# Phi from two Relu activations on the scalar engine, and a new order of all queues in a fused attention and two-layer FFN kernel

### Which function is being tuned?

```python
scores = scale * q @ k.T, causal mask;  a = softmax(scores);  local = a @ v
phi(x) = where(x > 0, x, exp(x) - 1) + 1
q_p = phi(q)
mem_out = (q_p @ M_prev) / (q_p . z_prev + 1e-6)
attn = g * mem_out + (1 - g) * local          # g = sigmoid(beta) per head
x = attn as rows of (B*S, H*D)                 # 2304 x 512
x = elu(x @ w_in1) @ w_out1                    # d_ff = 2048
x = (h * relu6(h + 3) / 6) @ w_out2,  h = x @ w_in2
```

### What does the change do?

1. Phi: `cut_q` and `phi_line` go from POOL. ACT gets `negative_q` (phi_exp = Relu(-q)) and `positive_q` (phi = Relu(q)), and `exp_q` now takes exp with scale -1. `phi_sum` stays on POOL.
2. Loads: `load_nat` becomes `load_rows` (q rows and z, semaphore `rows_loaded`) and `load_v` (v and M, `v_loaded`). `spread_r` is cut into `send_r` and `spread_r`, with `load_qk` of the next columns between them.
3. The first three weight tiles are split by halves (`hi_half` on ACT in six periods, `lo_weights(n, x)` on POOL in six periods), where one whole tile was split in three periods.
4. PE: `first_rows` and `turn(C00)` now come before `scores(.., 4)`; `scores(.., 0)` comes before `times_v(.., 2)`; `times_v(.., 4)` before `times_v(.., 3)`. The rest of the cyclic order is the same, only cut at another place.
5. DVE: `sum_first` before `max_rows(4)`, `split_chunk(C3)` before `max_rows(1)`, `max_rows(0)` before `split_chunk(PHI)`. ACT: `positive_q` between `low_first` and the rounding of C00, `negative_q` between the second exponential of tile 2 and the rounding of PHI. POOL: `scale_q` and `phi_sum` first, `phi_by_z`, `round_vm`, `low_vm`, `factors` last.

The core of the diff (the renamed offsets in `nat` and the host side are left out):

```diff
             for g in range(3, PAIRS + 4):
                 if is_pair(g - 4):
-                    spread_r(g - 4)
...
+                    send_r(g - 4)
                 if is_pair(g - 1):
                     load_qk(g - 1)
-                    load_nat(g - 1)
+                if is_pair(g - 4):
+                    spread_r(g - 4)
+                if is_pair(g - 1):
+                    load_rows(g - 1)
+                    load_v(g - 1)
...
-            def cut_q(p):
...
-                pool.tensor_scalar(phi_exp[:, :, :], q, 0.0, 1.0, ALU.min, ALU.mult).then_inc(q_cut, 1)
-
-            def phi_line(p):
...
-                pool.tensor_scalar(phi[:, u], q, 0.0, 1.0, ALU.max, ALU.mult).then_inc(phi_line_done, 1)
...
-            for g in range(2, PAIRS + 2):
-                if is_pair(g - 3):
-                    phi_by_z(g - 3)
-                    round_vm(g - 3)
-                if is_pair(g - 2) and g >= 3:
-                    scale_q(g - 2)
-                if is_pair(g - 2):
-                    cut_q(g - 2)
-                    phi_line(g - 2)
-                if is_pair(g - 3):
-                    factors(g - 3)
-                    low_vm(g - 3)
-                if is_pair(g - 5):
-                    store_x(g - 5)
+            for g in range(1, PAIRS + 2):
+                if is_pair(g - 1) and g >= 2:
+                    scale_q(g - 1)
+                if is_pair(g - 2):
+                    phi_sum(g - 2)
                 if is_pair(g - 3):
                     scale_phi(g - 3)
+                if is_pair(g - 4):
+                    store_x(g - 4)
+                if g in (8, 10, 12):
+                    lo_weights((g - 8) // 2, 0)
+                if g in (9, 11, 13):
+                    lo_weights((g - 9) // 2, 1)
+                if is_pair(g - 2):
+                    phi_by_z(g - 2)
+                if is_pair(g - 1):
+                    round_vm(g - 1)
+                if is_pair(g - 2):
+                    low_vm(g - 2)
+                    factors(g - 2)
...
+            def negative_q(p):
+                u = p % 2
+                act.wait_ge(rows_loaded[u], 16 * (p // 2 + 1))
+                if p >= 1:
+                    act.wait_ge(phi_done, p)
+                q = nat[:, u, Q_AT:Q_AT + QT * P].rearrange("p (t c) -> p t c", t=QT)
+                act.activation(phi_exp[:, :, :], q, ACT.Relu, scale=-1.0).then_inc(q_negated, 1)
+
+            def positive_q(p):
+                u = p % 2
+                if p >= 2:
+                    act.wait_ge(turned[TAIL], p - 1)
+                q = nat[:, u, Q_AT:Q_AT + QT * P].rearrange("p (t c) -> p t c", t=QT)
+                act.activation(phi[:, u], q, ACT.Relu).then_inc(phi_line_done, 1)
+
             def exp_q(p):
-                act.wait_ge(q_cut, p + 1)
-                act.activation(phi_exp[:, :, :], phi_exp[:, :, :], ACT.Exp).then_inc(phi_exp_done, 1)
+                act.wait_ge(q_negated, p + 1)
+                act.activation(phi_exp[:, :, :], phi_exp[:, :, :], ACT.Exp, scale=-1.0).then_inc(phi_exp_done, 1)
```

More of the change, by code:

```diff
@@ L174, in build @@
     qk_loaded = [semaphore(f"qk_loaded{i}") for i in range(2)]
-    nat_loaded = [semaphore(f"nat_loaded{i}") for i in range(2)]
+    v_loaded = [semaphore(f"v_loaded{i}") for i in range(2)]
+    rows_loaded = [semaphore(f"rows_loaded{i}") for i in range(2)]
     beta_loaded = semaphore("beta_loaded")
@@ L279, in spread_r @@
                 sp.dma_start(r_dram[p % 2], r_turned[0:2 * FULL + 1, :]).then_inc(r_sent, 16)
+            def spread_r(p):
                 sp.wait_ge(r_sent, 16 * (p + 1))
@@ L289, in _ @@
             load_qk(0)
-            load_nat(0)
+            load_rows(0)
+            load_v(0)
             sp.dma_start(beta_sb[:, :], beta.to_broadcast([P, H])).then_inc(beta_loaded, 16)
             load_qk(1)
-            load_nat(1)
+            load_rows(1)
+            load_v(1)
             def load_weights(n):
@@ L642, in _ @@
                 if is_pair(g - 1):
+                    scores(g - 1, 4)
                     scores(g - 1, 3)
@@ L652, in _ @@
                     first_values(g - 2, 1)
-            last = PAIRS - 1
[L655 to L665, removed]
+                    turn(g - 2, C11)
+                    turn(g - 2, C2)
+                if is_pair(g - 1):
+                    scores(g - 1, 1)
+                if is_pair(g - 2):
+                    turn(g - 2, C3)
+                    times_v(g - 2, 1)
+                    turn(g - 2, PHI)
+                if is_pair(g - 1):
+                    scores(g - 1, 0)
+                if is_pair(g - 2):
+                    times_v(g - 2, 2)
+                    turn(g - 2, TAIL)
+                    times_v(g - 2, 4)
+                    times_v(g - 2, 3)
+            last = PAIRS - 1
             turn(last, G)
@@ L716, in hi_weights, with hi_half @@
                 act.activation(w[:, n % KF, 0], stage[:, n % STAGES], ACT.Copy).then_inc(w_hi_done, 1)
+            def hi_half(n, x):
+                if x == 0:
+                    act.wait_ge(w_loaded[n], 32)
+                hi = act.activation(w[:, n, 0, x], stage[:, n, x], ACT.Copy)
+                if x == 1:
+                    hi.then_inc(w_hi_done, 1)
             def exp_last(p):
@@ L820, in gate_exponents @@
                 act.activation(beta_exp[:, :], beta_sb[:, :], ACT.Exp, scale=-1.0).then_inc(gate_exp, 1)
[L822 to L825, removed]
+            for g in range(1, PAIRS + 2):
+                if is_pair(g - 3):
+                    exp_rows(g - 3, 0, 1)
+                    round_chunk(g - 3, G)
+                if is_pair(g - 4):
+                    low_rows(g - 4)
+                    low_first(g - 4)
+                if is_pair(g - 2):
+                    positive_q(g - 2)
+                if is_pair(g - 3):
+                    round_chunk(g - 3, C00)
+                if is_pair(g - 2):
+                    exp_q(g - 2)
+                    exp_last(g - 2)
+                if g == 2:
+                    gate_exponents()
+                if is_pair(g - 3):
+                    round_chunk(g - 3, C01)
+                    round_chunk(g - 3, C10)
                 if is_pair(g - 2):
@@ L840, in _ @@
                     exp_rows(g - 2, 2, 1)
+                if is_pair(g - 1):
+                    negative_q(g - 1)
+                if is_pair(g - 3):
+                    round_chunk(g - 3, PHI)
+                if is_pair(g - 2):
                     exp_rows(g - 2, 1, 0)
                 if is_pair(g - 3):
[L843 removed]
                     round_chunk(g - 3, TAIL)
                 if is_pair(g - 2):
+                    exp_rows(g - 2, 0, 0)
                     exp_rows(g - 2, 1, 1)
[L847 to L860, removed]
[L861 to L877 removed]
+                if 6 <= g < 6 + 2 * EARLY:
+                    hi_half((g - 6) // 2, (g - 6) % 2)
+            last = PAIRS - 1
             exp_rows(last, 0, 1)
@@ L1095, in _ @@
                     norms(g - 2)
+                    row_stats(g - 2)
+                    split_chunk(g - 2, G)
+                if is_pair(g - 3):
+                    sum_x(g - 3)
             last = PAIRS - 1
[L1098 to L1100 removed]
             sum_first(last - 1)
```

106 lines of the change are left out of this document (28 added, 78 removed).

### What does the profiler show before the change?

One profiled execution on the slowest core, in us unless ns is written; L12 is line 12 of the kernel. 1 busy time (PEld: TensorE's weight loads), 2 busy tenths in 40 slices (PEclk: granted clock), 3 DMA queues, 4 the chain that ended last, 5 costly groups with the idle time before them and its releaser, 6 DMA issues.

```text
span 1058.8 us, 15807 instructions
## 1 busy us (share of the span) xinstructions
PE 1031.7 (97%) x5792; PEld 924.2 (87%) x5792; DVE 656.0 (62%) x1322; ACT 300.4 (28%) x737; POOL 244.9 (23%) x268
## 2 busy tenths in 40 slices
PE   6998899999999999999999999999999999999998
PEld 3776666668999999999999999999999999999997
DVE  4887778788865454454544577756556565565654
ACT  4887668776321121121211334001010010100100
POOL 8999999995000000000000000000000000000000
PEclk8999899999999999999999999999999999999999
DMA  4543344321420000000000033000000000000000
GB/s 153 162 156 106 128 132 133 114 76 42 141 100 1 1 1 0 0 0 0 0 0 0 0 119 101 18 1 31 0 30 0 0 30 0 30 0 0 30 0 30
DMA packets 22008, 49.35 MB, mean 47 GB/s; under 512 B 5184, under 2 KB 5328, under 8 KB 21968
## 3 DMA queue, kind: packets, MB, share of 16 engines
q1 hardware_dynamic: 21968, 48.85, 13.9%
HBM read 44.04 MB, written 4.79 MB: 46 GB/s over the span
## 4 chain that ended last, share of the span: by engine, by line
PE 83%; POOL 11%; DVE 3%; issue 1%; ACT 1%; DMA 1%; POOLq 0%; SPq 0%; DVEq 0%
PE ps L587 38%; PE ps L600 19%; PE ps L608 19%; POOL phi_exp L405 2%; PE ps L473 2%; POOL phi L412 2%; POOL phi_z L378 1%; POOL phi L418 1%; PE ps L552 1%; POOL v_split L362 1%; PE ps L512 1%; POOL phi L398 1%; DVE x_all L1015 1%; POOL x_all L370 1%; POOL w L341 1%
## 5 line engine op out<-in xcount | busy, mean ns | idle before, releaser
L587 PE MATMUL ps<-x_hi,w 128*128 128x384 f32 x1536 | 391.2, 335 | 0.0
L587 PEld LDWEIGHTS ps<-x_hi,w 128*128 128x128 f32 x1536 | 279.3, 188 | 7.3
L587 PE MATMUL ps<-x_lo,w 128*128 128x384 f32 x768 | 257.7, 335 | 0.0
L600 PE MATMUL ps<-h_hi,w 128*128 128x384 f32 x768 | 194.9, 334 | 0.0
L608 PE MATMUL ps<-w,h_hi 128*128 128x512 f32 x576 | 179.0, 391 | 0.0
L587 PEld LDWEIGHTS ps<-x_lo,w 128*128 128x128 f32 x768 | 144.1, 188 | 0.0
L600 PEld LDWEIGHTS ps<-h_hi,w 128*128 128x128 f32 x768 | 138.4, 188 | 0.3 <-DVE h_lo L1059 0.2
L1057 DVE CAST h_hi<-act_tmp 128x384 fp32r<-128x384 f32 x192 | 69.1, 360 | 101.2 <-PE ps L600 54.5
L600 PE MATMUL ps<-h_lo,w 128*128 128x384 f32 x384 | 128.3, 334 | 0.0
L808 ACT ACTIVATE e_act<-ps 128x384 f32<-128x384 f32 x96 | 47.2, 492 | 283.2 <-PE ps L587 283.1
L608 PEld LDWEIGHTS ps<-w,h_hi 128*128 128x128 f32 x576 | 106.9, 188 | 18.3
(11 more groups left out here) (119 smaller groups left out, 1234.8 us busy)
## 6 DMA issues: line engine op xcount, KB each, us to landing
nat<-nat_in SPq DMA_DIRECT2D x16, 768.0 KB, 4.4
qk<-qk_t SPq DMA_DIRECT2D x16, 608.0 KB, 5.2
stage<-w_in SPq DMA_DIRECT2D x32, 256.0 KB, 2.7
stage<-w_out SPq DMA_DIRECT2D x32, 256.0 KB, 2.9
out<-rows_out SPq DMA_DIRECT2D x18, 256.0 KB, 2.0
r_rows<-r_dram SPq DMA_DIRECT2D x32, 128.0 KB, 2.7
r_rows<-r_dram SPq DMA_DIRECT2D x32, 16.0 KB, 2.7
r_dram<-r_turned SPq DMA_DIRECT2D x16, 4.5 KB
```

The lines of the kernel that those rows point to most:

```text
L587: mm = pe.matmul(ps[:, bank:bank + CHUNK], w[:, n, wp, 0, cols], xp[:, m, :], start=(m == 0 and part == 0), stop=(m == KM - 1 and part == 2))
L600: mm = pe.matmul(ps[:, Y_AT + 512 * m:Y_AT + 512 * m + CHUNK], w[:, n, wp, 1, cols], hp[:, n % 2, :], start=(n == 0 and part == 0), stop=( ...
```

### How long did it take before?

| what | value |
|---|---|
| runs | 1060.09, 1060.11, 1060.68 us; median 1060.11 |
| the profiled execution | 1060.6 us, its span 1058.8 us |
| attention (until PE works at the FFN without a break) | up to about 261 us of the span |
| busy share of the span | PE 97%, PEld 87%, DVE 62%, ACT 28%, POOL 23% |

### What happened to the run time?

Run time went down by 1.4%.

| what | before | after |
|---|---|---|
| median of the runs, us | 1060.37 (4 runs) | 1045.90 (4 runs, 1045.47 to 1046.42) |
| profiled execution, its span, us | 1060.6, 1058.8 | 1046.28, 1044.5 |
| start of `turn(G)` of pair 1, us | 32.34 | 34.14 |
| interval of G, plain periods, us | 13.5 in the first two, 14.86 in the last ones | 13.72 (eight) |
| interval of G with weight work, us | 16.78, 18.42, 18.51 | 14.20 (six) |

The changed kernel is faster: ratio 0.9864, 95% interval 0.9847 to 0.9881. The prediction was 1041.5 us in a range of 1033 to 1054. Sign and range came out as forecast, and so did the main mechanism (POOL no longer sets the pace); the gain was 14.5 us where 18.6 were promised.

The account below looks back on a forecast made before the run. POOL was taken to bound the attention, just above a floor of 13.5 us. 8 x 13.4 + 6 x 13.9 = 190.6 against 210.3, less 1.8 at the start, plus 0.8 at the end, gave 1041.5 us, range 1033 to 1054.

Parts of the forecast that it names:

- POOL sets the pace, and its saving counts down to a floor near 13.5: Attention periods: POOL's 14.87 us bounds them; a faster POOL gains only down to the 13.5 PE, ACT and DVE need.
- The period, forecast 13.4 and 13.9: Interval of G in the attention: 13.4 us in eight plain periods, 13.9 in six with half a weight tile.
- the reserve: About 0.3 us of waits at C10 and C3 in early periods, which DVE's new order can shorten.
- Half a weight tile shows fully, +0.5 in six periods: ACT does 0.53 us more before the last exponential of tile 0, with no slack left at C00.
- The two Relus, 0.1 us on the path together: `negative_q` and `positive_q` on ACT, 0.63 us each, hidden in nearby waits of ACT but for 0.1 us.
- Start -1.8: Pair 0: `scores(1, 4)`, 1.96 us at the low clock, now runs after the wait at C00; 1.8 us charged.
- End +0.8: Pair 15: C00 waited 0.76 us for DVE; with POOL free the denominators are short, 0.8 us credited.
- Denominators short, since POOL is idle then: DVE's denominators take 0.18 us, not 0.48, in plain periods, as POOL has nothing else queued ahead of `factors`.
- The wait of POOL: POOL, busy about 10 of 13.4 us, would idle in front of `scale_q` (for DMA) and of `factors`.
- that rival: Slower by the loads: late data for `scale_q` stretch the period past 15.0 us, 1063 to about 1075; chance 0.06.
- Tables: Rival: Relu outside exp's table set on ACT, 5.1 us of table loads a period, near 1097; chance 0.04.
- One Relu on the path, about 1052: Rival: `positive_q` in the chain from `low_first` to `turn(C10)` costs 0.63 us every period; chance 0.19, with waits of that size.

Follow-up runs that it names:

- e5: The kernel before, old order of all queues, with POOL's `cut_q` and `phi_line` cut to one column after the first pairs: 1040.59 us.
- e12: The kernel before with both Relus on ACT, `negative_q` behind the rounding of PHI, `positive_q` between `low_rows` and `low_first`, weight tile whole: 1038.93 us.
- e1: The changed kernel with `negative_q` cut to one column for every pair after the first: 1045.83 us.
- e2: The changed kernel with `positive_q` cut to one column from the third pair on: 1046.08 us.
- e6: The kernel before with both Relus on ACT, `negative_q` ahead of the first exponential of tile 1, `positive_q` behind `low_first`, all else old: 1049.74 us.
- e4: The changed kernel with `scores(.., 4)` back in its old place on PE, ahead of `first_rows` and `turn(C00)`: 1048.85 us.
- e3: The changed kernel with min(q,0) back on POOL as `cut_q`, between `phi_by_z` and `round_vm`, and no `negative_q`: 1046.05 us.
- e10: e9 with `scores(1, 4)` ahead of C00 for the first pair only: 1045.38 us.
- e9: e8 with ACT's rounding of TAIL one exponential later and DVE's split of TAIL behind `norms`: 1047.28 us.
- e8: e3 with ACT's half weight tile moved to where `negative_q` stood, ahead of the rounding of PHI: 1044.09 us.

### Why the prediction came out as it did

- **POOL sets the pace, and its saving counts down to a floor near 13.5.** Right. (The mean of 15.02 is not 14.86 and the weight splits alone, which would be 15.4; PE's lead in the early periods took some of it off.) POOL went from 14.74 to 10.03 us busy in a period; e5 put the floor of the old order at 13.52.
- **The period, forecast 13.4 and 13.9, measured 13.72 and 14.20.** This is the step that failed: "I also see about 0.3 us of waits at C10 and C3 in the early periods, which the new order of DVE (C3 ahead of tile 1) can shorten". The size of the reserve was about right (13.52 - 13.29 = 0.23, all of it at C10 in the weight loads), its direction was not. The wait at C10 grew to 0.45. Measured from `turn(G)`, PE reaches C10 after 5.18 us in the new order (206.45 + 0.42 - 201.69) and after 5.32 in e12; its load can start, with C00 split by DVE, after 5.63 and 5.56. PE comes 0.14 earlier and DVE 0.07 later, together the 0.2 us. I had looked at the handoff that the move touches (C00, where PE indeed waits for nothing in plain periods) and taken the next one on trust. The fourteen periods took 195.00 us for a forecast of 190.6: 4.4 us, the whole miss.
- **Half a weight tile shows fully, +0.5 in six periods.** Right, 0.47 to 0.48.
- **The two Relus, 0.1 us on the path together.** Right in effect (e1 and e2: nothing), and the duration too: 0.75 and 0.74 us, at the upper bound that I had given. But the reason given, a gap of ACT near by, is no general rule: e6 has the Relus beside the same gaps and pays 0.8 us.
- **Start -1.8.** Measured -1.80, but in part by luck. By e4 against e1 to e3, and by e10 against e9, the move of `scores(1, 4)` costs 0.9 to 1.1 us. The rest comes from the clock. The prediction took the 1.96 us of `scores(1, 4)` for time at the low clock; the mean granted clock in that stretch of the trace before was 0.63, and it was 0.69 from 20 to 23 us, where the profiled execution of the changed kernel had 0.50. Executions of one order of PE differ by up to 1.5 us at this point (G of pair 1 at 33.29 in e3, 34.77 in e8).
- **End +0.8.** Right, and for the reason given: the denominators of pair 15 took 1.17 us before, while POOL worked at `low_vm`, and 0.18 after.

```profile
243.59 1.17 DVE L1007 TENSOR_TENSOR den<-stats,eps 128x20 f32<-128x20 f32 x1
...
243.16 1.55 POOL L362 TENSOR_TENSOR v_split<-nat,v_split 128x640 fp32r<-128x640 f32 x1
```

- **Denominators short, since POOL is idle then.** Right in the number: 0.178 to 0.180 us in all sixteen. The reason is half right. POOL is idle there because `round_vm`, which stands ahead of `factors` in its queue, waits for `first_rows`; the prediction had nothing queued ahead of `factors`. And an idle POOL is not what it takes. The short one of the earlier trace rows, at 33.32, fell into POOL's `phi_line`:

```profile
31.92 2.35 POOL L412 TENSOR_SCALAR phi<-nat 128x640 f32<-128x640 f32 x1
```

In the trace before, the six short ones (0.18) all began 1.13 us or more after the start of a `cut_q` or `phi_line` and inside it; the ten long ones began within 0.45 us of the start of an instruction of POOL, and nine of them ended 0.75 to 0.76 us after that start. In e3, e8, e9 and e10 fifty more fall inside a `cut_q`, 1.09 us or more after its start, and each took 0.18. The Trainium skill, page "SBUF — State Buffer", section "Who interferes with whom", has a two-input VectorE instruction contend with a GpSimd instruction that reads SBUF. The long ones agree; the short ones, under a `cut_q` or `phi_line` that reads SBUF, do not fit the rule as it stands, and the measurement decides. So the two durations of the earlier trace rows were no support for the rule.

- **The wait of POOL** I had put before `scale_q`, for the load. It stands before `round_vm`, for `first_rows` of PE. The loads show no wait in the periods (landing 4.6 us for the 5.2 of the earlier trace rows), so that rival was far off.
- **Tables.** One table load in the whole program, at 0.7 us, with 2 x 16 Relus among exps and Copies. The rule of the Trainium skill, page "ScalarE: Activation LUTs", section "Table sets: the hidden batching unit", that relu is in every set, agrees with it.
- **One Relu on the path, about 1052.** Not in this kernel (e2), but close to what the same Relus do in the old order (e6, 1049.7), by a mechanism near the one written there: the wait at `low_first` is a part of it, the late maximum of tile 0 another.

Left open: no run took the split loads, the new order of POOL or the split of the weight tiles alone out of the changed kernel; that they are not needed is shown only by e12, which has none of them. Nor was either Relu moved alone from e6 to e12.

### What carries over to other kernels?

In a pipeline of several engines with queues written by hand, take the matmuls of TensorE alone as the floor (here 13.29 us), and list every wait of its weight loads for other engines: here their sum was the rest of the period to within 0.1 us, and the largest one named the handoff to work on. A link of the chain of waits is worth its length only if no other branch arrives at the same time; ask of each link which branch is next, and look for the stretch that all share. Work added to an engine should go into a wait that the trace shows there, ahead of the waiting instruction, and not ahead of one that another engine is waiting for: the same two activations cost 0.8 us a period or nothing, by their places alone. And compare the start of two kernels only with an eye on the granted clock there.

### What was unexpected of the hardware?

- A Relu of 128x640 float32 takes 0.74 to 0.75 us on ACT, while the maximum or minimum of the same shape on POOL took 2.36. POOL's multiplication by a scalar, `scale_q`, of that shape takes 0.73. It has a second operation too (a multiplication by 1.0), so it is not the second operation that costs; and `round_vm` multiplies 128x128 from the same tile `nat` in 0.30 us. That leaves the min and max themselves as the likely cause of the threefold time. No run changes only that.
- The additions for the denominators on DVE (128x20, two inputs from SBUF) wait for POOL only near the start of a `cut_q` or `phi_line`: long within 0.27 us of its start, 0.18 from 1.09 us on, in 56 cases. Behind the start of `low_vm`'s 1.54 us they wait to its end, up to 1.53 us (e8, pair 0).
- In two profiled executions with the same order of PE (e3 and e8) the granted clock rose from 0.50 about 2.4 us apart, at 24 and 26.4 us, after PE had been busy for 2.74 and 2.35 of the 3 us up to 23. G of pair 1 came 1.5 us apart. Differences of a microsecond between single executions of this kernel can be that.
